# Two 64-row matmuls in place of two stacked 128-row ones, in the first layer's input projection

## The diff under test

In the first layer the eighth matmul of each of a step's two products (low weights x [high; low] activations, 128 rows) becomes one with 64 rows (low weights x high activations). The one of `a` uses rows 0 to 63; the one of `b` uses rows 64 to 127, on a second copy of the high activations that ScalarE puts there (`xs[64:P, 5]`), once per group. Both are issued last in the step, one behind the other. The second layer's products are as they were. The loops over a layer's groups are written out on all engines, with constant column slices.

```diff
-        xs = sb(ctx, "x_parts", [P, 5, T], F32R)
+        xs = sb(ctx, "x_parts", [P, 6, T], F32R)
...
-                self.cols = bass.ds(g * TG, TG)
+                self.cols = slice(g * TG, (g + 1) * TG)
 
         def through_the_mlps(engine, group, finish):
-            group(Group(0, 0), None)
-            with engine.Fori(1, NG) as g:
-                group(Group(0, g), Group(0, g - 1))
-            group(Group(1, 0), Group(0, NG - 1))
-            with engine.Fori(1, NG) as g:
-                group(Group(1, g), Group(1, g - 1))
-            finish(Group(1, NG - 1))
+            before = None
+            for layer in range(2):
+                for g in range(NG):
+                    now = Group(layer, g)
+                    group(now, before)
+                    before = now
+            finish(before)
...
                 r = rows_of(kc)
+                if kc == KC - 1:
+                    nc.scalar.activation(xs[64:P, 5, g * TG:(g + 1) * TG], banks[0:r, XT_BANK[n], :], ACT.Identity)
                 nc.scalar.activation(xs[0:r, kc, g * TG:(g + 1) * TG], banks[0:r, XT_BANK[n], :],
                                      ACT.Identity).then_inc(xh_done, 1)
...
-                for a in range(1 if G.layer else 2):
-
-                    terms = [(0, 0, 0), (0, 0, 3), (1, 0, 0), (0, 1, 1), (0, 1, 4), (1, 1, 1), (0, 2, 2), (1, 2, 2)]
-                    ins = products(banks[:, 2 * (j % 2) + a, :],
-                                   [(w[:, part, (a * KC + kc) * P:(a * KC + kc + 1) * P], xs[:, xi, G.cols])
-                                    for part, kc, xi in terms])
+                terms = [(0, 0, 0), (0, 0, 3), (1, 0, 0), (0, 1, 1), (0, 1, 4), (1, 1, 1), (0, 2, 2)]
+                if G.layer:
+                    ins = products(banks[:, 2 * (j % 2), :],
+                                   [(w[:, part, kc * P:(kc + 1) * P], xs[:, xi, G.cols])
+                                    for part, kc, xi in terms + [(1, 2, 2)]])
+                else:
+                    for a in range(2):
+                        for n, (part, kc, xi) in enumerate(terms):
+                            nc.tensor.matmul(banks[:, 2 * (j % 2) + a, :],
+                                             w[:, part, (a * KC + kc) * P:(a * KC + kc + 1) * P], xs[:, xi, G.cols],
+                                             start=(n == 0), stop=False)
+
+                    for a, half, xi in ((0, slice(0, 64), 2), (1, slice(64, P), 5)):
+                        ins = nc.tensor.matmul(banks[:, 2 * (j % 2) + a, :],
+                                               w[half, 1, (a * KC + 2) * P:(a * KC + 3) * P], xs[half, xi, G.cols],
+                                               start=False, stop=True)
                 ins.then_inc(p1_done, 1)
```

## The computation

```python
def _moe_ref(x, w_a, w_b, w_out):          # 320 -> 1536 -> 320
    a = x @ w_a
    b = x @ w_b
    return (a * b @ w_out).astype(np.float32)

def _moe2_ref(x, w_in, w_out):             # 320 -> 2048 -> 320
    h = x @ w_in
    g = np.maximum(0.01 * h, h)
    return (g @ w_out).astype(np.float32)

def reference(**kwargs):
    ...
    attn_out = _attn_ref(**attn_kwargs)
    x = np.ascontiguousarray(attn_out.transpose(0, 2, 1, 3)).reshape(B * S, H * D)
    x = _moe_ref(x=x, **moe_kwargs)
    return _moe2_ref(x=x, **moe2_kwargs)
```

## Where the time went without the edit

| | |
|---|---|
| time, median of 3 | 529.52 us (527.53 to 529.55) |
| span of the profiled execution | 525.4 us |
| TensorE matmuls busy | 469.3 us, 89% of the span, 2708 instructions |
| TensorE weight loads busy | 423.1 us, 81% |
| VectorE, ScalarE, GpSimd busy | 252.9, 190.9 and 159.8 us |
| mean granted TensorE clock | 0.955; 1.00 from 148.7 us on |
| first layer's steps | from 148.7 to about 358 us |

### Profiler output for the unedited kernel

How to read it: one execution, slowest core, us unless ns; L and a number is a source line. 1 busy time by engine, 2 the same in 40 slices (tenths; PEclk the granted TensorE clock), 3 DMA queues, 4 the chain that set the end, 5 groups by cost and what they waited for, 6 DMA issues and landing times.

```text
span 525.4 us, 7436 instructions
## 1 busy us (share of the span) xinstructions
PE 469.3 (89%) x2708; PEld 423.1 (81%) x2708; DVE 252.9 (48%) x335; ACT 190.9 (36%) x363; POOL 159.8 (30%) x109
## 2 busy tenths in 40 slices
PE   0185887796699999999999999999999999999997
PEld 0175877686688888888888888899989989989996
DVE  7239889999966341331212312144333333343333
ACT  4565676666042211222213212143323323333322
POOL 7336565556849990000000254550000000000000
PEclk9996778978889999999999999999999999999999
DMA  7996875770314440000000022110000100010001
GB/s 233 300 226 213 223 158 186 206 167 24 103 69 129 132 133 28 1 0 1 1 0 0 0 82 82 55 55 2 1 0 2 51 0 1 1 50 0 0 0 51
DMA packets 9864, 38.97 MB, mean 74 GB/s; under 512 B 1376, under 2 KB 3008, under 8 KB 7632
## 3 DMA queue, kind: packets, MB, share of 16 engines
q1 hardware_dynamic: 9840, 38.66, 26.0%
HBM read 36.63 MB, written 2.02 MB: 74 GB/s over the span
## 4 chain that ended last, share of the span: by engine, by line
PE 80%; DVE 9%; DMA 4%; issue 4%; ACT 1%; POOL 1%; SPq 0%; DVEq 0%; ACTq 0%; POOLq 0%
PE banks L848 48%; PE banks L978 28%; DVE prob_low L634 3%; DMA qk_buf<-qk 3%; DVE den L714 2%; PE banks L897 2%; DMA o_sigmoid<-og 2%; PE banks L944 1%; DVE inter_s L724 1%; POOL qk_parts L269 1%; DVE prob L627 1%; PE banks L992 1%; DVE x L730 0%; DVE qk_parts L269 0%; ACT state_parts L482 0%
## 5 line engine op out<-in xcount | busy, mean ns | idle before, releaser
L848 PE MATMUL banks<-x_parts,w_slots_high 128*128 (+1 forms) x648 | 157.2, 391 | 0.0
L530 ACT ACTIVATE a_copy<-banks 128x512 f32<-128x512 f32 x84 | 50.3, 599 | 265.3 <-PE banks L848 265.3
L848 PEld LDWEIGHTS banks<-x_parts,w_slots_high 128*128 128x128 f32 x648 | 119.4, 188 | 22.4
L978 PE MATMUL banks<-w_slots_high,hidden_high 128*128 128x320 f32 x432 | 95.7, 308 | 0.3 <-DVE hidden_low L784 0.3
L772 DVE TENSOR_TENSOR hidden<-banks,a_copy 128x512 f32<-128x512 f32 x36 | 24.9, 692 | 131.3 <-ACT a_copy L530 131.3
L776 DVE SCALAR_TENSOR_TENSOR hidden<-banks,a_copy 128x512 f32<-128x512 f32 x48 | 33.2, 692 | 107.6 <-ACT a_copy L530 107.3
L978 PEld LDWEIGHTS banks<-w_slots_high,hidden_high 128*128 128x128 f32 x432 | 74.4, 188 | 4.6 <-DVE hidden_low L784 0.6
L978 PE MATMUL banks<-w_slots_high,hidden_low 128*128 128x320 f32 x216 | 66.7, 309 | 0.0
L784 DVE TENSOR_TENSOR hidden_low<-hidden,hidden_high 128x512 fp32r<-128x512 f32 x84 | 64.4, 766 | 0.1
L536 ACT ACTIVATE hidden_high<-hidden 128x512 fp32r<-128x512 f32 x84 | 52.3, 623 | 0.3 <-DVE hidden L776 0.3
L848 PE MATMUL banks<-x_parts,w_slots_low 128*128 (+1 forms) x216 | 52.3, 391 | 0.0
(11 more groups left out here) (102 smaller groups left out, 630.1 us busy)
## 6 DMA issues: line engine op xcount, KB each, us to landing
qk_buf<-qk SPq DMA_DIRECT2D x24, 320.0 KB
w_raw<-w SPq DMA_DIRECT2D x12, 544.0 KB, 3.6
weights<-a_scratch SPq DMA_DIRECT2D x6, 1024.0 KB, 9.0
w_raw<-w SPq DMA_DIRECT2D x16, 352.0 KB, 2.9
tok_buf<-tok SPq DMA_DIRECT2D x6, 656.0 KB, 9.6
qk_buf<-qk SPq DMA_DIRECT2D x12, 192.0 KB
o_sigmoid<-og SPq DMA_DIRECT2D x2, 960.0 KB, 6.5
out<-x SPq DMA_DIRECT2D x6, 320.0 KB, 2.3
```

The source lines that it names most:

```text
L530: act.activation(acp[:, j % 2], banks[:, 2 * (j % 2), :], ACT.Identity).then_inc(copy_done, 1)
L848: ins = nc.tensor.matmul(out, lhs, rhs, start=(n == 0), stop=(n == len(pairs) - 1))
L978: ins = nc.tensor.matmul(banks[:, OUT + i, 0:DM], h[:, j % NHB, t], w[:, part, o0:o0 + DM], start=(j == 0 and n == 0), stop=(j == G.tiles ...
```

## Timing with the edit

New time over old: 1.0174, so slower.

| | before | after |
|---|---|---|
| time, median of 4 runs each | 528.52 us (524.59 to 529.55) | 536.70 us (533.78 to 538.90) |
| ratio, 95% interval | | 1.0174 (1.0121 to 1.0227) |
| span of the profiled execution | 525.4 us | 534.5 us (536.18 us timed) |
| TensorE matmuls busy | 469.3 us | 477.5 us, 2708 instructions as before |
| weight loads busy | 423.1 us | 415.5 us |

Three of the runs before have the median 529.52 us, from which the prediction counts; with the fourth, 524.59 us, it is 528.52 us.

The account below looks back on a forecast made before the run. The prediction took TensorE to bound the kernel where the change acts; -8.2 (overlap) + 0.2 (loads) + 0.25 (copy) = about -7.8 us, so 529.5 - 7.8 = 521.7 us, range 519.5 to 527.5.

Parts of the forecast that it names:

- TensorE sets the end here: First-layer steps, 5.41 us each, have nothing but TensorE in between, so time taken from its stream shortens the kernel directly.
- The two halves run side by side: Last two input matmuls of each first-layer step take one matmul's time: 36 x 0.228 = 8.2 us saved.
- Three weight loads fit under two matmuls: At each pair, its two loads and the following one, about 0.36 us, hide under 0.456 us; 0.2 us allowed in all.
- The strongest way to the other side: First-layer halves do not overlap, stalls of 0.06 us a step: about 532 us with the copy; slower by over 0.5%: 0.05.
- ScalarE's extra copies of the high activations: One 0.6 us copy per group; only the first, ahead of VectorE's last subtraction, delays TensorE, by about 0.25 us.
- The written-out loops: Loops over the groups: no gain, as steps keep 5.41 us within and across turns, leaving no branch time to win.

## Review

### Why the prediction was wrong

The kernel became 1.7% slower, 536.7 us against 528.5 (ratio 1.0174, interval 1.0121 to 1.0227), where 521.7 us was forecast. The main cause: in these traces TensorE does not load weights ahead across a change between 128-row and 64-row matmuls. Each first-layer step now has two such changes, into the pair and out of it; they cost about 0.39 us, more than the 0.228 us that the pair saves by running side by side. Net 0.17 us a step, 6.1 us in 36 steps. With the pair alone turned back into two whole-row matmuls, and the written-out loops and the copies kept, the step went from 5.58 back to 5.41 us and the kernel took 528.76 us beside 527.13 us of the kernel before.

Point by point:

- **TensorE sets the end here, so what is taken from its stream shortens the kernel.** Right. Steps of the first layer follow each other with nothing but TensorE between them, and the lengthening of the step came out of the end one to one.
- **The two halves run side by side and save one matmul of 0.228 us.** Right. In the trace both start together, and with both matmuls on the same half, so that they could not overlap, the step grew from 5.58 to 5.82 us, by one matmul.
- **Three weight loads fit under two matmuls, so nearly nothing of them shows (0.2 us in all).** This is the step that failed. It was read from 42-column attention matmuls that follow each other every 0.12 us, each with its own load. Those all have 128 rows, so they tell how fast loads stream and not whether a load may start early. At the change of the number of rows none did: the loads of the pair, and the one behind it, started together with their own matmuls. The term was 36 x 0.39 = about 14 us and not 0.2. The Trainium skill's page "TensorEngine Tiling (Array Packing)", under Key Properties, states that changing the tiling mode, not just the tile, drains TensorE; this case's traces agree, with about 0.39 us for in and out together. A row to size it by stood in the trace of the kernel before, where attention matmuls with 40 rows follow such with 128 (shown in the last section): about 0.18 us at one change. Taken twice a step that is 36 x 0.36 = 13 us, an estimate that already outweighs the 8.2 us to be saved.
- **The strongest way to the other side.** Stalls from half loads or from the change between whole and half array were named, but only together with "the halves do not overlap", and sized at 0.06 us a step. The halves overlapped and the stall was 0.39 us a step all the same: a complete overlap does not rule out a stall, and the time is the sum of the two.
- **ScalarE's extra copies of the high activations cost about 0.25 us.** Small, as thought, but the size is open: in the profiled execution of the changed kernel the first copy, 0.59 us, stood in the chain of waits ahead of the first layer, and TensorE waited 0.93 us there for VectorE's subtraction behind it, which makes the low part; with whole rows put back and the copies kept, TensorE did not wait there. The written-out loops were forecast to bring nothing; loops and copies together cost 1.4 us (0.1 to 2.6). Which of the two costs how much was not taken apart.

Why the cost belongs to the change of rows and not to the 64-row matmuls: with both on the same half the second took 392 ns, like a whole one in the stream (389); with the pair issued twice in a row the step was 5.81 us, so a second pair costs just 0.23 us; with the two 64-row matmuls seven whole ones apart, so that there are four changes and no overlap, the step was 6.19 us and the kernel took 558.7 us. By the count of changes, 5.41 + 2 x 0.39 = 6.19.

The sum: 6.1 us from the steps and about 1.4 us from loops and copies make 7.5 us, inside the interval of the ratio (1.21% to 2.27% of 528.5, 6.4 to 12.0 us). The two profiled spans differ by 9.1 us because the changed kernel's first layer also started 3.0 us later; 0.93 us of that is the wait for the subtraction behind the copy. Most of the rest lies in attention code that the change leaves alone: VectorE's last subtraction for the attention matmuls ended 2.0 us later (144.97 us against 143.00), and the twelve matmuls behind it took 2.75 us at a granted clock of 0.50 (1.2 GHz), after 2.43 us of idle time, against 1.59 us at 1.00 (2.4 GHz) after 1.60 us of idle time. Ahead of the first layer such things vary: with the same code up to there, the four variants started it at 149.42, 151.80, 152.13 and 155.75 us, the changed kernel at 151.72. But all traces with the loops written out start it later than the one trace of the kernel before (148.74), so whether loops and copies have a part in that is not shown. The steps, which repeat 36 times in one trace, do not depend on it.

### What to carry to other kernels

Halving the rows to run two matmuls side by side pays by the batch, not by the pair: a visit to half-array matmuls from a stream of whole ones costs about 0.39 us here, and each 512-column pair gives back 0.228 us, so by these numbers two pairs in one visit are needed before it pays (2 x 0.228 = 0.456; an estimate, as no such kernel was run), and more to make it worth while. Count the changes of the number of rows in the stream and price them by a place in a trace where the rows change; a row of equal matmuls, however short, cannot show them. Look in the weight loads' timeline: a load that starts with its own matmul, and not with the one ahead, is where the time goes.

### What the runs showed of the hardware

- The cost of one change between 128-row and 64-row matmuls has two parts. The matmul behind it starts about 0.09 us later than in the steady stream (0.31 against 0.228 us), and, its load being unhidden, is itself about 0.105 us longer (median records of 495 to 498 ns against 389 for 512 columns), which delays the one after it. Twice 0.09 and twice 0.105 are the 0.39 us. Why the first part is 0.09 us the traces do not say.
- The change of rows was there to be read in the kernel before. At 87 us, with a granted clock of 1.00, attention matmuls with 40 rows follow such with 128, with no idle time between them; matmuls, then loads (start us, us, what):

```profile
87.30 0.27 PE L848 MATMUL banks<-v_low,prob_high 128*128 128x42 f32 x1
87.41 0.27 PE L848 MATMUL banks<-v_high,prob_low 128*128 128x42 f32 x1
87.61 0.41 PE L848 MATMUL banks<-state_high,to_high 40*120 40x336 f32 x1
87.86 0.31 PE L848 MATMUL banks<-state_low,to_low 40*120 40x336 f32 x1
```

```profile
87.38 0.19 PEld L848 LDWEIGHTS banks<-v_high,prob_low 128*128 128x128 f32 x1
87.61 0.18 PEld L848 LDWEIGHTS banks<-state_high,to_high 40*120 40x120 f32 x1
87.71 0.18 PEld L848 LDWEIGHTS banks<-state_low,to_low 40*120 40x120 f32 x1
```

  The first 40-row load starts with its own matmul, though VectorE had finished the last of the operands at 86.50 us; the second starts 0.15 us ahead of its own. The first 40-row matmul comes 0.20 us behind the one ahead, in place of 0.12, and the second 0.25 us behind the first, in place of about 0.15 (an estimate, 336/320 of the 0.147 us of an output matmul): 0.08 + 0.10 = 0.18 us for this one change. The first record is 0.41 us long, the second 0.31.
- Between 64-row matmuls loads are hidden again: 0.23 us more for the second of two on the same half, and 0.23 us more for a second pair behind the first.
